# Start of a fused attention, expert and MLP kernel: who makes the first heads' copies and clears, and how y and w_out are moved

### Which function is being tuned?

```python
# attention: 4 batches x 8 heads, 576 positions, head size 64, causal by blocks of 64
scores = np.where(mask, q @ k.T / 8, -1e9)
x = softmax(scores) @ v                    # -> (2304, 512)
# experts: noisy top 2 of 8, D = 512, F = 1024
noisy = x @ w_gate + log1p(exp(x @ w_noise)) * noise
top2, top2_w = softmax of the two largest of noisy
y = sum over the two e of top2_w * (relu(x @ w1[e]) @ w2[e])
# MLP: 512 -> 2048 -> 512
h = y @ w_in
out = (h * clip(h + 3, 0, 6) / 6) @ w_out
```

### What was edited?

- The copies of the high parts of heads 0 and 1 (k_aux, q_lh) go from VectorE to ScalarE.
- The clears of the pads go from VectorE (all between head 0's fourth and fifth maximum) to GpSimd, ahead of its mask rows, which then wait for one source of rows each. What is left on VectorE (v_aug) comes after the maxima of head 0 and of head 1, the gate weights after those of head 0.
- v_gates(0) goes from head 0's maxima to behind the second part of head 0's scores; the clears wait where they are used.
- Loads: q and k of pair 1 ahead of v_tr; v of pair 0 behind the mask rows' copies; v of pair 1 at head 3; the first four weight units one each at heads 5, 6, 7 and 9 instead of together at the start.
- The first part of y is stored as two subtiles and one, in place of three at once.
- The loads of w_out wait until the third pair of gathers of y has landed.

```diff
@@ sync
             load_qk(0)
             sp.dma_start(gate_raw[:], w_gates).then_inc(gate_loaded, 16)
+            load_qk(1)
             load_vt(0)
-            load_qk(1)
-            load_v(0)
             sp.wait_ge(rows_made, 2)
...
+            load_v(0)
             load_vt(1)
-            load_v(1)
-            sp.wait_ge(rows_sent, 32 * (RING - EARLY))
-            sp.wait_ge(rows_placed, 2 * EARLY)
-            for u in range(STG):
-                load_w((u, u, True), w_src(0, u))
...
+                if h == 3:
+                    load_v(1)
...
+                if h in FIRST_AT:                       # (5, 6, 7, 9)
+                    if h == FIRST_AT[0]:
+                        sp.wait_ge(rows_sent, 32 * (RING - EARLY))
+                        sp.wait_ge(rows_placed, 2 * EARLY)
+                    u = FIRST_AT.index(h)
+                    load_w((u, u, True), w_src(0, u))
...
+            sp.wait_ge(g_loaded[S2 - 1], 32)
             for u in range(WPE):
                 load_w((WPE * total + WPE + u, u % STG, False), mlp_src(WPE + u))
@@ gpsimd
-            pool.wait_ge(rows_zeroed, 2)
+            g.memset(ones[:], 1.0).then_inc(ones_ready, 1)
+            g.memset(q_lh[:, :, S:SP_].bitcast(F32), 0.0)
+            g.memset(k_hl[:, :, S:SP_].bitcast(F32), 0.0)
+            for i in range(2):
+                g.memset(v_tr[i][:, S:SP_], 0.0)
+                g.memset(ex[i][:, EXC:EXW], 0.0)
+            g.memset(k_aux[0:DH, :, S:SP_].bitcast(F32), 0.0).then_inc(side_pads, 1)
+            pool.wait_ge(side_pads, 1)
+            pool.wait_ge(rows_zeroed[0], 1)
...
+            pool.wait_ge(rows_zeroed[1], 1)
@@ scalar
+            def early_k(h):
+                a.activation(k_aux[0:DH, h, 0:S], k_raw[0][0:DH, h, :], ACT.Copy).then_inc(early_high, 1)
+            def early_q(h):
+                a.activation(q_lh[DH:P, h, 0:S], q_raw[0][:, h, :], ACT.Copy).then_inc(early_high, 1)
             for h in range(3):
                 high_q(h)
+                if h < EARLY:
+                    early_k(h)
                 high_k(h)
+                if h < EARLY:
+                    early_q(h)
...
-                        y_store(t, 0)
+                        act.wait_ge(y_act, 3 * t + 1)
+                        act.wait_ge(y_dve, 2 * t + 1)
+                        y_store(t, 0, 0, 2)
+                        act.wait_ge(y_act, 3 * t + 2)
+                        y_store(t, 0, 2, 3)
@@ vector
-                high_copies(h)
...
+            def clear_v(i):
+                d.memset(v_aug[i][BLK:P, :, FULL, :], 0.0)
+                d.memset(v_aug[i][0:BLK, :, FULL, DH:ON], 0.0)
+                d.memset(v_aug[i][:, :, 0:FULL, DH:ON], 0.0)
+                d.memset(v_all[i][:, 2 * NT * ON:], 0.0).then_inc(v_cleared, 1)
+                dve.wait_ge(v_cleared, i + 1)
+                d.memset(v_aug[i][:, :, 0:FULL, DH:DH + 1], 1.0)
+                d.memset(v_aug[i][0:BLK, :, FULL, DH:DH + 1], 1.0).then_inc(v_pads, 1)
+                dve.wait_ge(v_pads, i + 1)
...
                 row_max(h, 2, 0)
+                row_max(h, 3, 1)
+                if h < EARLY:
+                    clear_v(h)
                 if h == 0:
-                    other_pads()
-                row_max(h, 3, 1)
-                if h % 2 == 0:
+                    place_gates()
+                if h == 1:
+                    v_gates(0)
+                elif h % 2 == 0 and h > 0:
                     v_gates(h // 2)
@@ tensor, maxima(h), tile 4
                             pe.wait_ge(max_done, 5 * h)
+                        if h >= 2:
                             pe.wait_ge(vg_done, (h + 1) // 2)
@@ tensor, order of a head
                 if more:
-                    if h % 2 == 0 and h >= 0:
+                    if h == -1:
+                        v_gates(0)
+                    elif h % 2 == 0 and h >= 0:
                         v_gates((h + 2) // 2)
...
                     maxima(h + 2, (1,))
-                    if h == -2:
-                        v_gates(0)
```

More of the change, by code:

```diff
@@ L236, in build_attention_moe @@
         pads_ready = sem("pads_ready")
+        side_pads = sem("side_pads")
+        v_cleared = sem("v_cleared")
+        v_pads = sem("v_pads")
+        ones_ready = sem("ones_ready")
         gates_zeroed = sem("gates_zeroed")
@@ L243, in build_attention_moe @@
         rows_sent = sem("rows_sent")
-        rows_zeroed = sem("rows_zeroed")
+        rows_zeroed = [sem(f"rows_zeroed{n}") for n in range(2)]
         noise_loaded = [sem(f"noise_loaded{b}") for b in range(B)]
@@ L343, in build_attention_moe @@
         SEND_AT = STEP_AT[0][8] + 5
+        FIRST_AT = (5, 6, 7, 9)
         EXP_PARTS = [(0, 448), (448, 896), (896, 1408), (1408, 1600)]
@@ L553, in _ @@
             sp.wait_ge(out_stored, 16 * NT2)
-            for part in range(2):
-                sp.wait_ge(y_stored[part], 16 * E)
+            sp.wait_ge(y_stored[0], 32 * E)
+            sp.wait_ge(y_stored[1], 16 * E)
             for par in range(2):
@@ L628, in _ @@
                 low_parts(h)
-            g.memset(ones[:], 1.0).then_inc(const_step, 1)
-            steps[0] += 1
-            pool.wait_ge(const_step, steps[0])
+            pool.wait_ge(ones_ready, 1)
             then(g.affine_select(out=before[:], in_=ones[:], compare_op=ALU.is_gt, fill=0.0,
@@ L702, in _ @@
                 wait_reg(xg_loaded[j], 16 * total + 16)
-            wait_reg(y_stored[0], 16 * total)
+            wait_reg(y_stored[0], 32 * total)
             pool.wait_ge(y_zeroed, 16 * SUB * E)
@@ L816, in y_out, with y_store @@
                 a.activation(ybuf[:, j, :], bank[:, j, :], ACT.Copy).then_inc(y_act, 1)
[L818 to L823, removed]
+            def y_store(t, part, j0, j1):
                 rows = y_slots[bass.ds(t * TM, TM), :].rearrange("(j p) d -> p j d", p=P)
-                subs = slice(*PARTS[part])
-                act.dma_start(rows[:, subs, :], ybuf[:, subs, :]).then_inc(y_stored[part], 16)
+                act.dma_start(rows[:, j0:j1, :], ybuf[:, j0:j1, :]).then_inc(y_stored[part], 16)
             def expert_tile(t, slot):
@@ L840, in expert_tile @@
                     if part == 0:
-                        for stored in y_stored:
-                            act.wait_ge(stored, 16 * t)
+                        act.wait_ge(y_stored[0], 32 * t)
+                        act.wait_ge(y_stored[1], 16 * t)
                         y_out(t, 0)
                         y_out(t, 2)
-                        y_store(t, 0)
+                        act.wait_ge(y_act, 3 * t + 1)
[3 more added lines that the diff above has]
+                        y_store(t, 0, 2, 3)
                 y_out(t, 4)
-                y_store(t, 1)
+                act.wait_ge(late_zeroed, 16 * (SUB - LEAD))
+                act.wait_ge(y_act, 3 * t + 3)
+                act.wait_ge(y_dve, 2 * t + 2)
+                y_store(t, 1, LEAD, SUB)
             act.wait_ge(slots_ready, 1)
@@ L905, in mask_rows @@
                     d.tensor_tensor(dst[AUX:MROW + 1, r, :], mask_src[n], mask_src[n], ALU.max).then_inc(rows_placed, 1)
[L907 to L912, removed]
             for n, (src, fill) in enumerate(zip(mask_src, ((1.0, 0.0, 0.0), (NEG, 1.0, 0.0)))):
@@ L916, in _ @@
                 d.memset(src[32:33, 0:S], fill[1])
-                d.memset(src[32:33, S:SP_], fill[2]).then_inc(rows_zeroed, 1)
+                d.memset(src[32:33, S:SP_], fill[2]).then_inc(rows_zeroed[n], 1)
             d.memset(q_aux[0:DH, :, S:SP_].bitcast(F32), 0.0)
@@ L921, in _, with place_gates @@
             dve.wait_ge(pads_ready, 2)
+            for n in range(2):
+                dve.wait_ge(rows_zeroed[n], 1)
             for h in range(EARLY):
                 mask_rows(h)
-                high_copies(h)
[L926 to L942, removed]
+            def clear_v(i):
[7 more added lines that the diff above has]
+                dve.wait_ge(v_pads, i + 1)
+            def place_gates():
                 dve.wait_ge(gates_zeroed, 1)
@@ L1207, in expert_tile @@
                     if part == 0:
-                        for stored in y_stored:
-                            dve.wait_ge(stored, 16 * t)
+                        dve.wait_ge(y_stored[0], 32 * t)
+                        dve.wait_ge(y_stored[1], 16 * t)
                         y_out(t, 1)
@@ L1321, in v_gates @@
                 pe.wait_ge(vt_loaded[pair % 2], 16 * (pair // 2) + 16)
-                pe.wait_ge(max_done, 10 * pair + (2 if pair else 5))
+                pe.wait_ge(max_done, 10 * pair + (2 if pair else 7))
                 if pair == 0:
                     pe.wait_ge(gate_placed, 2)
+                    pe.wait_ge(side_pads, 1)
                 for t in range(NT):
@@ L1370, in scores @@
                         if h == 0:
-                            pe.wait_ge(pads_ready, 6)
+                            pe.wait_ge(side_pads, 1)
                     if 4 * h + n >= 3:
@@ L1387, in outputs @@
```

(2 more changed lines are left out.)

### What did one profiled run look like?

How to read it: one execution, slowest core, us unless ns; L and a number is a source line. 1 busy time by engine, 2 the same in 40 slices (tenths; PEclk the granted TensorE clock), 3 DMA queues, 4 the chain that set the end, 5 groups by cost and what they waited for, 6 DMA issues and landing times.

```text
span 1176.7 us, 18224 instructions
## 1 busy us (share of the span) xinstructions
PE 1126.0 (96%) x6614; PEld 1030.0 (88%) x6615; DVE 495.8 (42%) x1018; ACT 406.3 (35%) x757; POOL 260.1 (22%) x325
## 2 busy tenths in 40 slices
PE   3999999976999999999999999899999999999998
PEld 2999999965989899989898989789999999999997
DVE  6455656664333334333333333454333333333322
ACT  2555555521333333333333333343222232222222
POOL 6656656572100000000000000611010000100000
PEclk9999999996999999999999999899999999999999
DMA  9688777505654343434343444430111011100000
GB/s 229 143 195 200 181 163 166 137 13 165 153 155 156 122 155 121 160 116 156 120 159 117 143 133 159 163 107 25 39 36 45 18 36 45 32 31 0 28 1 27
DMA packets 88693, 127.97 MB, mean 109 GB/s; under 512 B 33660, under 2 KB 43132, under 8 KB 88640
## 3 DMA queue, kind: packets, MB, share of 16 engines
q1 hardware_dynamic: 75824, 95.54, 28.9%
q0 software_dynamic: 7440, 21.25, 6.1%
q10 hardware_dynamic: 5376, 10.49, 2.9%
HBM read 86.99 MB, written 31.07 MB: 100 GB/s over the span
## 4 chain that ended last, share of the span: by engine, by line
PE 91%; DVE 2%; POOL 2%; issue 1%; ACTq 1%; ACT 1%; DMA 1%; SPq 0%; DVEq 0%; POOLq 0%
PE bank L1281 24%; PE bank L1283 24%; PE bank L1282 23%; PE bank L1394 9%; PE bank L1314 3%; PE bank L1378 2%; PE bank L1377 2%; PE bank L1326 2%; PE bank L1441 2%; POOL token_at L657 1%; PE bank L1357 1%; PE bank L1502 1%; ACTq L370 0%; DVE negmax L955 0%; ACTq L369 0%
## 5 line engine op out<-in xcount | busy, mean ns | idle before, releaser
L1252 DVE SCALAR_TENSOR_TENSOR gg<-tt,bank 128x384 f32<-128x384 f32 x96 | 53.2, 554 | 201.8 <-ACT tt L878 201.8
L1394 PE MATMUL bank<-v_aug,ex 128*128 128x128 f32 x960 | 129.9, 278 | 0.0
L878 ACT ACTIVATE tt<-bank 128x384 f32<-128x384 f32 x96 | 47.2, 492 | 231.8 <-PE bank L1283 231.8
L1394 PEld LDWEIGHTS bank<-v_aug,ex 128*128 128x128 f32 x960 | 122.5, 193 | 2.5
L955 DVE TENSOR_REDUCE negmax<-bank 128x1 fp32r<-128x576 f32 (+4 forms) x160 | 83.6, 540 | 91.5 <-PE bank L1314 89.1
L676 POOL DMA_INDIRECT xg<-x_rows,idx x40 | 38.5, 963 | 369.2 <-DVE xtl L1176 360.9
L770 ACT ACTIVATE ex<-bank 128x448 f32<-128x448 f32 (+2 forms) x128 | 61.0, 503 | 83.0 <-PE bank L1378 83.0
L1200 DVE SCALAR_TENSOR_TENSOR ht0l<-bank,ht0h 128x384 fp32r<-128x384 f32 (+1 forms) x64 | 31.4, 491 | 126.3 <-ACT ht0h L834 126.3
L1281 PE MATMUL bank<-xth,wa 128*128 128x384 f32 (+1 forms) x256 | 80.7, 315 | 2.4 <-DVE xtl L1176 1.5
L1200 DVE SCALAR_TENSOR_TENSOR ht1l<-bank,ht1h 128x384 fp32r<-128x384 f32 (+1 forms) x64 | 31.4, 491 | 121.7 <-ACT ht1h L834 121.7
L1282 PE MATMUL bank<-xtl,wa 128*128 128x384 f32 (+1 forms) x256 | 80.0, 312 | 0.0
(11 more groups left out here) (214 smaller groups left out, 2937.2 us busy)
## 6 DMA issues: line engine op xcount, KB each, us to landing
stage<-in_moe_w SPq DMA_DIRECT2D x64, 512.0 KB, 3.6
y_slots<-ga SPq DMA_DIRECT2D x42, 256.0 KB, 3.8
k_raw<-in_k_t SPq DMA_DIRECT2D x30, 288.0 KB, 5.2
y_slots<-ybuf ACTq DMA_DIRECT2D x8, 768.0 KB, 5.7
v_tr<-in_v_t SPq DMA_DIRECT2D x16, 288.0 KB, 5.1
out<-obuf SPq DMA_DIRECT2D x6, 768.0 KB, 3.5
q_raw<-in_q_t SPq DMA_DIRECT2D x15, 288.0 KB, 4.1
k_aux<-k_hl SPq DMA_DIRECT2D x30, 144.0 KB, 2.7
```

Source lines behind the costliest of these rows:

```text
L878: a.activation(tt[:], bank[:, 3 + f % 4, 0:T2], ACT.Relu, bias=0.5, scale=1.0 / 6.0).then_inc(relu_ready, 1)
L1252: d.scalar_tensor_tensor(out=gg[f % 2][:], in0=tt[:], scalar=1.0, in1=bank[:, 3 + f % 4, 0:T2], op0=ALU.min, op1=ALU.mult).then_inc(g_read ...
L1394: last = t_.matmul(bank[:, O_BANK + i, t * ON:t * ON + WN], ex[h % 2][:, at:at + P], v_all[pair % 2][:, v_at:v_at + WN], start=c == 0, sto ...
```

### How fast was the old version?

| | |
|---|---|
| median of three runs | 1178.1 us (1176.74 to 1179.16) |
| the profiled execution, its own time | 1178.43 us |
| its span in the trace | 1176.7 us |
| TensorE busy | 1126.0 us (96%) |
| VectorE, ScalarE, GpSimd busy | 495.8, 406.3, 260.1 us |
| the chain that ended last | TensorE 91%, VectorE 2%, GpSimd 2% |
| TensorE busy, 0 to 30 us | 9.62 us |
| TensorE busy, 30 to 100 us | 70.00 us |
| DMA, 0 to 30 us | 0.92 of the engines' time, 229 GB/s |

### What was predicted before the run?

The prediction took VectorE to bound the start, ahead of TensorE's dense work. Its terms, 5.5 + 3.5 - 0.7 - 0.5 + 0.5 = 8.3 us, gave 1169.8 us, range 1166.3 to 1173.3.

### Did it help?

The kernel now needs 0.96% less time.

| | before | after |
|---|---|---|
| median of four runs | 1178.24 us (1176.74 to 1179.16) | 1166.86 us (1165.66 to 1167.97) |
| span of the profiled execution | 1176.7 us | 1164.7 us |
| TensorE busy | 1126.0 us | 1123.2 us |

The ratio is 0.9904 (95% interval 0.9887 to 0.9922): 11.4 us faster, against 8.3 forecast. The time lies just inside the range.

A forecast was written before the change was run, and what follows sets the result against it.

The forecast's parts named there:

- what bounds the start and the path through it: At the start VectorE bounds the kernel; what counts is how much earlier TensorE's dense work begins, about 8.3 us.
- 5.5 us for the first maximum: At the start, the first row maximum moves from 15.20 to about 9.7 us, through the copies and earlier mask rows.
- the block of clears: At the start, clears from 18.20 to 21.72 us no longer precede head 0's last maximum: 3.5 us less.
- 0.7 us given back: Before head 1's first maximum, v_aug's clears and gate weights, about 1.4 us, half hidden by TensorE's product: 0.7 us back.
- The sum for the start: TensorE's dense work begins about 8.3 us earlier: 5.5 + 3.5 - 0.7.
- the deduction for waits on the loads: At head 2's and head 4's loads, which should follow the earlier schedule: 0.5 us taken off for waits on them.
- everything behind it follows: After the start, all later work moves with the roughly 8.3 us lead, since TensorE is saturated from 30 us on.
- 0.5 us from the gathers: At the turn to the MLP, where TensorE waits 3.0 us, gathers undisturbed by w_out give perhaps 0.5 us.
- The rival: At the first MLP tile, w_out's first units come late and TensorE stands at each: about 1181 us; chance of slower 0.03.

### Why was the prediction right, and where it was not?

**The main cause of the 11.4 us.** TensorE's dense work begins 8.8 to 9.6 us earlier, because VectorE no longer has the first heads' copies and most clears ahead of the row maxima, and because the loads of the next heads arrive in time for that. It takes both. The new order of the loads alone, in the old kernel: 1178.5 us, no gain. The new work on the engines with the old loads: 1177.5 us. Both together: 1166.9 us. The four weight units (2 MB) are most of the loads' part: with them alone back at the start the kernel took 1175.95 us. The other parts of the start, put back one at a time, cost 6.2 us (the copies, 1173.04) and 4.0 us (the clears and the gate weights, 1170.88); these hold their share of what happens later in attention and at the turn to the experts, so they don't add up to 11.4. The earlier mask rows and the new place of the gate product were not put back by themselves.

**Right: what bounds the start and the path through it.** The prediction said that VectorE's work ahead of the row maxima holds TensorE back. It counted the copies and the earlier mask rows as 5.5 us for the first maximum (measured 5.9, 15.20 to 9.28), the block of clears as 3.5 us (18.20 to 21.72 before; it went), and 0.7 us given back for the clears and gate weights now ahead of head 1's first maximum (measured 1.1: at head 0's row of maxima the lead was 12.4 us, at head 1's next product 11.2; the block took 2.0 us, 12.81 to 14.84, where 1.4 was estimated). The sum for the start, 8.3 us with the deduction for waits on the loads left out, compares with 8.8 us at head 1's row of maxima and 9.6 at head 2's. The last 0.9 us came as TensorE left its slow products earlier: head 1's row of maxima took 0.81 us before and 0.48 after.

**Right in sum, not in its split: the first maximum.** The prediction took 4.0 us of it from the copies and 1.5 from the mask rows. With the copies alone back on VectorE the first maximum came at 15.07 us, hardly earlier than the old 15.20, though the mask rows were still early: GpSimd then began its low parts earlier too, and the four copies, beside them, took 5.1 us in place of 4.0. So without the move of the copies the earlier mask rows gave 0.1 us.

**Wrong: the loads as a deduction of 0.5 us.** The prediction let the early weight loads leave the start and took off 0.5 us for the waits on loads that stay. The wait was of that size in the changed kernel (0.50 us on ScalarE for pair 2). But the step priced only what remained, not what the change had to remove: without the move of the loads the wait was 8.9 us, and the gain 0.9. The queue of the kernel with only the weight units put back shows it. Head 2's copies and pair 2's q and k were issued behind 2 MB of weights, at 17 to 20.7 us; TensorE then waited 4.36 us for the copies and ScalarE took pair 2 at 30.3 us instead of 23.2. Before the change the same delay was hidden: ScalarE needed pair 2 only at 32.2 us, and did not wait. The Trainium skill, page "DMA: Bandwidth & Descriptors", section "Queues, rings and completion order", says that on each DMA engine descriptors are consumed in ring order, and that a later one may still finish its write before an earlier one. The run with only the weight units back agrees: pair 2's q and k, issued behind the units, landed at 27 to 30 us, behind all of them, while the first of head 2's copies, issued 0.5 us after the last unit, landed at 24.3 us, 0.4 us ahead of it.

**Right for long, then wrong: "everything behind it follows".** The lead of 9.6 us at head 2 was still 9.6 at head 29. It fell to 7.65 at head 30 and was 8.5 at head 31: VectorE's small routing steps met GpSimd's tensor operations there, 0.72 us for a step that takes 0.20, and a row maximum came 1.9 us late. It then rose to 11.0 us at the experts' first gathered rows. The old kernel's chain went through GpSimd's sends of token numbers there, one indirect DMA each 1.28 us to the last at 265.65 us; the new one's sends ended 11.65 us earlier and out of the chain, which now goes through the routing of the last batch. GpSimd was ahead by the 9.6 us of the attention at its first sends, and its waits for sends to land fell from 16.8 to 14.8 us. Two ends of the turn, taken from these two traces (routing, 26.66 us after head 31's row of maxima; sends, 9.40 us after the last), foretell the first gathered rows in the six kernels that have one or more parts of the change put back, or the loads alone, within 0.8 us, in five of them within 0.1. The chain of waits of the old kernel held GpSimd's sends at the turn (19.3% of 225 to 300 us); the prediction didn't look there. Another 0.8 us came in the first expert tile, where the granted clock rose from 0.50 to 1.00 sooner; as the old kernel with only the loads reordered was faster still in this stretch (the tile's first layer took 5.90 us, against 7.07 before and 6.31 after) without being faster in all, that is not shown to be the change's.

**Not settled: 0.5 us from the gathers.** The prediction gave the late parts, y stored in two pieces and w_out held back until gathers have landed, 0.5 us at the turn to the MLP. With y stored in one piece and w_out loaded at once, the stretch from the first expert product to the first MLP product took 478.93 us, with both late parts 478.99. One wait at that turn went (0.7 us for GpSimd's sum) and another grew by 0.8 (1.5 us for VectorE's). So the traces show no gain where it was forecast. That kernel's median, 1168.66 us, is all the same 1.8 us above; its trace lost 3 us earlier, in attention, with the granted clock at 0.50 after a wait. Whether the late parts hold part of the 1.8 us stays open.

**The rival did not come.** The prediction feared that w_out's first units would be late. TensorE shows no wait for them: the wait ahead of the first MLP product is 3.0 us as before, on VectorE's low part.

So the mechanism of the start was right, and the time lies inside the range by 0.6 us only. The 12.0 us between the two traces are 9.6 at head 2 (7.8 forecast, with the loads' deduction), less 1.1 at heads 30 and 31, 2.5 at the turn to the experts, 0.9 from there to the first MLP product and 0.1 in the rest; of all but the first the forecast had only 0.5, for a stretch that shows none. That the time still fell into the range is in part luck: the 1.1 us lost at heads 30 and 31, which was not forecast either, took back some of what was missing, and in the other traces this loss is anything from none to 4.8 us.

### What carries over to other kernels?

When a start is shortened, list what the next stage waits for in the new schedule, with the queue position of each load: work moved off one engine and the order of the loads can each be worth next to nothing alone (here 0.9 us and none) and 11 us together. Large loads that are needed late (here weights, first read at 50.8 us in the old kernel) go behind small ones needed soon. And a lead is not carried through a kernel unchanged: at each turn, take both chains that end there, since the one that was second sets how much of the lead arrives.

### What did the runs show of the hardware?

VectorE's copies of 64 x 576, with two operands in SBUF, took 0.75 us where no tensor operation of GpSimd was under way as they began (8.43 and 9.22 us in the kernel before), and 1.23 to 1.37 us where one was; small routing steps went from 0.20 to 0.72 and 0.78 us. It goes the other way too: the two GpSimd operations from 9.23 us, begun just behind such a copy, took 2.72 us together, where pairs of them from 16.65 us on took 1.5 to 1.6. The Trainium skill, page "SBUF — State Buffer", section "SBUF: two separate sides", says that such a VectorE operation and a GpSimd operation that reads SBUF take one shared pair of ports as an exclusive lock. The traces agree that the two hold each other up; they don't show which form the lock has.

A wait of TensorE of 1.91 us left the granted clock at 1.00 in one trace, one of 1.96 us in another was followed by 0.50 (1.2 GHz) for the next 4 us. In the first 30 us of the kernel before the granted clock reads 1.00, yet a head's row of maxima (four products) took 0.81 us at 25.84 us and 0.48 us at 40.58: at the start the record alone doesn't tell the speed.
